# Routing logits of the next layer from transposed rows on TensorE instead of multiply-reduces on VectorE

## What was changed

Every output tile of the first layer is transposed on TensorE (`turn_output`), copied by VectorE to `yT`, and multiplied by the gate matrix on TensorE (`next_gates`); VectorE copies the eight logits out. The multiply-reduces on VectorE and the broadcast copy of the gate matrix that they read are gone. "Up" starts when the high half of its input is there and runs the products with the low half last; "down" does the same. The copy of the next row indices (`src_now`) moves from VectorE to GpSimd. Buffers are laid out anew in SBUF, which is not shown.

```diff
                         pool.wait_ge(src_ready, 1)
                         row_no = src_list[:, j:j + 1]
                     else:
+                        pool.wait_ge(gathered, j * 16)
+                        g.tensor_copy(src_now[:, 0:1], src_list[:, bass.ds(j, 1)]).then_inc(src_ready, 1)
                         pool.wait_ge(src_ready, j - (STATIC - 2))
                         row_no = src_now[:, 0:1]
...
                         act.wait_ge(y_stored, j * 16)
                         if layer == 0:
-                            act.wait_ge(l_step, j * (E + 1))
+                            act.wait_ge(y_tr, j)
...
-                            act.dma_start(wg2[:, :, :], w_gate2_t.rearrange("(o e) d -> o e d", o=1).to_broadcast(
-                                [P, E, DM])).then_inc(wg_in, 16)
...
-                    act.wait_ge(y_tr, 1)
-                    a.activation(hid[:, 0:DM], psum[:, 4, :], ACT.Copy).then_inc(y_tr_ev, 1)
...
-                def next_rows(j):
-                    w.tensor_copy(src_now[:, 0:1], src_list[:, bass.ds(j, 1)]).then_inc(src_ready, 1)
...
-                def next_logits(j, experts):
-
-                    if layer == 1:
-                        return
-                    dve.wait_ge(y_ev, j + 2)
-                    done = j * (E + 1) + experts[0]
-                    for i, e in enumerate(experts):
-                        if i >= 2:
-                            dve.wait_ge(l_step, done + i - 1)
-                        w.tensor_tensor_reduce(psum[:, 6 + i % 2, :], y_sb[:, :], wg2[:, e, :], 1.0, 0.0, ALU.mult,
-                                               ALU.add, l_now[:, e:e + 1]).then_inc(l_step, 1)
-                    dve.wait_ge(l_step, done + len(experts))
-                    if experts[-1] == E - 1:
-                        w.tensor_copy(logits[:, bass.ds(j, 1), 0:E], l_now[:, :].unsqueeze(1)).then_inc(l_step, 1)
-                        dve.wait_ge(l_step, done + len(experts) + 1)
+                def y_turned(j):
+
+                    dve.wait_ge(y_tr, j + 1)
+                    w.tensor_copy(yT[:, :], psum[:, 6, :]).then_inc(y_tr_ev, 1)
+
+                def next_logits(j):
+
+                    dve.wait_ge(next_mm, j + 1)
+                    w.tensor_copy(logits[:, bass.ds(j, 1), 0:E], psum[:, 7, 0:E].unsqueeze(1)).then_inc(next_ev, 1)
...
                 def tile(j, last=False):
                     if not last:
-                        dve.wait_ge(gathered, (j + 2) * 16)
-                        if not isinstance(j, int):
-                            next_rows(j + 2)
                         x_in_out(j + 1)
-                    if not isinstance(j, int):
-                        next_logits(j - 2, LATER)
+                    gated = layer == 0 and not isinstance(j, int)
+                    if gated:
+                        y_turned(j - 2)
                     hT_out(j)
+                    if gated:
+                        next_logits(j - 2)
                     if last:
-                        next_logits(j - 1, range(E))
                         return
-                    next_logits(j - 1, FIRST)
                     split_after(0, j)
                     split_after(1, j - 1)
 
-                if layer == 0:
-                    dve.wait_ge(wg_in, 48)
                 tile(1)
                 with dve.Fori(2, NTILE - 1) as j:
                     with dve.If(j < rest + 2):
                 tile(rest + 2, last=True)
                 if layer == 0:
                     restart_at_tiles(NTILE)
-                    dve.wait_ge(last_logits, 1)
-                    chain.link(w.tensor_copy(logits[:, bass.ds(rest + 2, 1), 0:E], psum[:, 0, 0:E].unsqueeze(1)))
+                    for j in (rest + 1, rest + 2):
+                        y_turned(j)
+                        next_logits(j)
+                    dve.wait_ge(next_ev, rest + 3)
...
                 def up(j, slot, split):
 
                     pe.wait_ge(lo_done[0], split * HALF_PIECES)
-                    pe.wait_ge(x_inT_ev, j + 1)
+                    pe.wait_ge(x_split, j + 1)
 
                     def products(at):
 
-                        for i in range(KD):
-                            for x, ws in ((x_hi, (w_hi, w_lo)), (x_lo, (w_hi,))):
-                                for wt in ws:
-                                    for c in range(2):
-                                        o = at + i * F + c * 512
-                                        ins = m.matmul(psum[:, c, :], x[:, i, :], wt[:, o:o + 512],
-                                                       start=(i == 0 and x is x_hi and wt is w_hi),
-                                                       stop=(i == KD - 1 and x is x_lo))
+                        for c in range(2):
+                            for i in range(KD):
+                                o = at + i * F + c * 512
+                                for wt in (w_hi, w_lo):
+                                    m.matmul(psum[:, c, :], x_hi[:, i, :], wt[:, o:o + 512],
+                                             start=(i == 0 and wt is w_hi), stop=False)
+                        pe.wait_ge(x_inT_ev, j + 1)
+                        for c in range(2):
+                            for i in range(KD):
+                                o = at + i * F + c * 512
+                                ins = m.matmul(psum[:, c, :], x_lo[:, i, :], w_hi[:, o:o + 512], start=False,
+                                               stop=(i == KD - 1))
                         ins.then_inc(h_mm, 1)
 
                     in_slot(slot, products)
                 def down(j, slot, split):
                     pe.wait_ge(lo_done[1], split * HALF_PIECES)
                     pe.wait_ge(y_ev, j + 1)
-                    pe.wait_ge(hT_lo, j + 1)
+                    pe.wait_ge(hT_hi, j + 1)
 
                     def products(at):
                         for i in range(KF):
                             o = at + W1_SIZE + i * DM
-                            for x, wt in ((hid_hi, w_hi), (hid_hi, w_lo), (hid_lo, w_hi)):
-                                ins = m.matmul(psum[:, 5, :], x[:, i, :], wt[:, o:o + DM],
-                                               start=(i == 0 and x is hid_hi and wt is w_hi),
-                                               stop=(i == KF - 1 and x is hid_lo))
+                            for wt in (w_hi, w_lo):
+                                m.matmul(psum[:, 5, :], hid_hi[:, i, :], wt[:, o:o + DM],
+                                         start=(i == 0 and wt is w_hi), stop=False)
+                        pe.wait_ge(hT_lo, j + 1)
+                        for i in range(KF):
+                            o = at + W1_SIZE + i * DM
+                            ins = m.matmul(psum[:, 5, :], hid_lo[:, i, :], w_hi[:, o:o + DM], start=False,
+                                           stop=(i == KF - 1))
                         ins.then_inc(y_mm, 1)
 
                     in_slot(slot, products)
+
+                def turn_output(j):
+                    pe.wait_ge(y_ev, j + 2)
+                    for i in range(KD):
+                        ins = m.transpose(psum[:, 6, i * P:(i + 1) * P], y_sb[:, i * P:(i + 1) * P], ident[:, :])
+                    ins.then_inc(y_tr, 1)
+
+                def next_gates(j):
+                    pe.wait_ge(y_tr_ev, j + 1)
+                    if not isinstance(j, int):
+                        pe.wait_ge(next_ev, j)
+                    for i in range(KD):
+                        ins = m.matmul(psum[:, 7, 0:E], yT[:, i * P:(i + 1) * P], wg2_cols[:, i, :], start=(i == 0),
+                                       stop=(i == KD - 1))
+                    ins.then_inc(next_mm, 1)
 
...
                 transpose_hidden(0)
                 up(1, slot, split)
 
-                with pe.Fori(1, NTILE - 1) as j:
+                def tile(j):
+                    slot, split, slot_next, split_next = (slot_of(j - 1), split_before(j - 1), slot_of(j + 1),
+                                                          split_before(j + 1))
+                    gated = layer == 0 and not isinstance(j, int)
+                    transpose_in(j + 1)
+                    if gated:
+                        turn_output(j - 2)
+                    down(j - 1, slot, split)
+                    transpose_hidden(j)
+                    if gated:
+                        next_gates(j - 2)
+                    up(j + 1, slot_next, split_next)
+
+                tile(1)
+                with pe.Fori(2, NTILE - 1) as j:
                     with pe.If(j < rest + 2):
-                        slot, split, slot_next, split_next = (slot_of(j - 1), split_before(j - 1), slot_of(j + 1),
-                                                              split_before(j + 1))
-                        transpose_in(j + 1)
-                        down(j - 1, slot, split)
-                        transpose_hidden(j)
-                        up(j + 1, slot_next, split_next)
```

(59 more changed lines are left out.)

## The program it belongs to

```python
def moe(x, w_gate, w1, w2):            # x [2304, 512], 8 experts, F = 1024
    logits = x @ w_gate
    e_idx = argmax(logits, axis=1)
    probs = softmax(logits)
    for e in range(8):
        mask = e_idx == e
        h = maximum(x[mask] @ w1[e], 0.0)
        out[mask] = gate_w[mask, None] * (h @ w2[e])   # layer 1: also times a sigmoid output gate
x = attention(q, k, v)
x = moe(x, ...)      # first layer
return moe(x, ...)   # second layer
```

## The kernel as it stood

| | |
|---|---|
| time, median of 3 runs | 844.0 us (839.35 to 845.44) |
| the profiled execution | 840.69 us, span 838.5 us |
| TensorE (PE) busy | 759.5 us, 91% |
| VectorE (DVE) busy | 500.9 us, 60% |
| ScalarE (ACT) busy | 349.1 us, 42% |
| GpSimd (POOL) busy | 179.1 us, 21% |

### One profiled run, no edit

The page is one execution under the profiler, slowest core; times in us unless marked ns, Lnnn a source line. Parts: engine busy times, 40 slices in busy tenths (PEclk is TensorE's granted clock), DMA queues, the critical chain, the costliest instruction groups (busy, mean ns, idle before and its releaser), DMA issues.

```text
span 838.5 us, 16454 instructions
## 1 busy us (share of the span) xinstructions
PE 759.5 (91%) x5039; PEld 624.4 (74%) x5040; DVE 500.9 (60%) x984; ACT 349.1 (42%) x466; POOL 179.1 (21%) x203
## 2 busy tenths in 40 slices
PE   4589888888999999999989997899999999999993
PEld 3468677678788777887767876768888888888872
DVE  5667667636775877878888866851344542465200
ACT  3355554434244353534454345012445444456211
POOL 1464574421011111111111110001121121121111
PEclk9988899967999999999999998989999999999998
DMA  9988632282681644445555440241444731652110
GB/s 176 188 163 195 133 94 68 68 307 96 213 326 38 212 163 138 151 137 186 190 177 197 136 141 26 96 144 38 130 155 138 235 138 46 226 192 89 38 38 15
DMA packets 101285, 118.14 MB, mean 141 GB/s; under 512 B 63231, under 2 KB 67839, under 8 KB 101120
## 3 DMA queue, kind: packets, MB, share of 16 engines
q1 hardware_dynamic: 90256, 88.22, 36.1%
q0 software_dynamic: 7200, 22.55, 7.4%
q10 hardware_dynamic: 3792, 6.87, 2.3%
HBM read 100.58 MB, written 18.09 MB: 142 GB/s over the span
## 4 chain that ended last, share of the span: by engine, by line
PE 51%; DVE 18%; issue 11%; ACT 6%; POOL 4%; DVEq 3%; ACTq 2%; SPq 2%; DMA 1%; POOLq 0%
PE psum L1220 18%; PE psum L1197 18%; DVE w_lo L780 4%; DVE psum L942 4%; ACT w_hi L592 3%; PE psum L1207 3%; POOL prob L418 2%; PE psum L1124 2%; PE psum L1034 2%; PE psum L1182 1%; DVE l_now L942 1%; PE psum L1101 1%; SPq L315 1%; ACTq L626 1%; DVE x_lo L925 1%
## 5 line engine op out<-in xcount | busy, mean ns | idle before, releaser
L780 DVE TENSOR_TENSOR w_lo<-staged,w_hi 128x1024 f32 (+1 forms) x128 | 148.1, 1220 | 38.4 <-ACT w_hi L592 37.3
L1220 PE MATMUL psum<-w_hi,hid_hi 128*128 128x512 f32 x352 | 142.2, 404 | 7.7 <-DVE hid_lo L931 6.4
L1220 PE MATMUL psum<-w_hi,hid_lo 128*128 128x512 f32 x352 | 138.3, 393 | 0.0
L1220 PE MATMUL psum<-w_lo,hid_hi 128*128 128x512 f32 x352 | 137.7, 391 | 0.0
L931 DVE TENSOR_TENSOR hid_lo<-psum,hid_hi 128x1024 fp32r<-128x1024 f32 x44 | 53.9, 1225 | 128.9 <-ACT hid_hi L637 126.8
L1197 PE MATMUL psum<-w_hi,x_hi 128*128 128x512 f32 x352 | 115.2, 408 | 15.7 <-DVE x_lo L925 15.4
L592 ACT ACTIVATE w_hi<-staged 128x1024 f32 (+1 forms) x128 | 124.6, 1049 | 10.2 <-issue 10.2
L637 ACT ACTIVATE hid_hi<-psum 128x1024 fp32r<-128x1024 f32 x44 | 45.2, 1026 | 193.1 <-PE psum L1207 193.1
L942 DVE CUSTOM_DVE_ANT_0 psum<-y_sb,wg 128x512 f32<-128x512 f32 x168 | 110.7, 721 | 4.1 <-issue 4.1
L1197 PE MATMUL psum<-w_lo,x_hi 128*128 128x512 f32 x352 | 111.3, 398 | 0.0
L1197 PE MATMUL psum<-w_hi,x_lo 128*128 128x512 f32 x352 | 111.1, 397 | 0.0
(11 more groups left out here) (180 smaller groups left out, 980.1 us busy)
## 6 DMA issues: line engine op xcount, KB each, us to landing
staged<-in_moe_w SPq DMA_DIRECT2D x128, 512.0 KB, 5.1
y_rows<-y_sb POOLq DMA_DIRECT2D x22, 256.0 KB, 2.3
v<-in_v SPq DMA_DIRECT2D x8, 576.0 KB
x_rows<-x_out ACTq DMA_DIRECT2D x18, 256.0 KB, 2.9
q_raw<-in_q SPq DMA_DIRECT2D x16, 256.0 KB, 5.0
k_raw<-in_k SPq DMA_DIRECT2D x16, 256.0 KB, 4.9
v_win<-in_v SPq DMA_DIRECT2D x28, 140.0 KB
wg<-in_w_gate_t ACTq DMA_DIRECT2D x1, 2048.0 KB, 9.7
```

The costliest lines, as they stand in the source:

```text
L780: w.tensor_tensor(w_lo[:, at], staged[:, c * PIECE:(c + 1) * PIECE], w_hi[:, at].bitcast(F32), ALU.subtract).then_inc(lo_done[half], 1)
L1220: ins = m.matmul(psum[:, 5, :], x[:, i, :], wt[:, o:o + DM], start=(i == 0 and x is hid_hi and wt is w_hi), stop=(i == KF - 1 and x is hid ...
```

## A guess before measuring

The prediction took TensorE to become the only limit of the first layer's loop. From 844 us, +24 - 17 - 1.5, about +5 us, was given as 848 us, between 837 and 856.

## On the chip

New time over old: 1.0062, so slower.

The changed kernel takes 848.26 us (median of 13 runs, 843.89 to 851.21), the kernel before in the same comparison 842.01 (837.63 to 847.12). The ratio is 1.0062, with a 95% interval of 1.0038 to 1.0087: 3 to 7 us slower, about 5.2. The profiled execution after took 843.89 us (span 842.2), that before 840.69 (span 838.5).

A forecast was written before the change was run, and what follows sets the result against it.

The forecast's parts named there:

- TensorE's 17 us of stalls: First layer's tile loop: TensorE idles 13.3 us for x_lo and 3.8 for hid_lo behind VectorE's multiply-reduces; nearly all should go.
- the relief: First layer's loop: taking 110.7 us of multiply-reduces off VectorE, counted with the new product order as -17 and -1.5 us.
- The price: First layer's tiles: added transposes and gate products on TensorE, 1.25 us a tile, 19 tiles in full, 24 us.
- The other side: First layer's tiles: eight gate products take about 0.4 us back to back, addition 15 us, kernel near 839 us.
- About 1.5 us won outside the loop: Outside 262 to 560 us: about 1.5 us gained, since 2.6 of "down"'s 6.4 us wait for hid_lo lie there.
- earlier gathers, splits and stores win nothing: First layer's loop: ScalarE and GpSimd start this work earlier, with no gain once TensorE is full.
- The sum, +5 us: Whole kernel: +24 for added TensorE work, -17 and -1.5 for ended waits, about +5 us.

## Looking back

### Why the prediction was right

The main cause: moving the logits to TensorE gives every tile of the first layer about 1.3 us more work on an engine that then has no gap left, and this costs more than the stalls that it ends. With the order of the products and the index copy changed and only the logits left on VectorE, the first layer's tiles took 303.2 us and the kernel 839.05; with the logits moved as well 310.9 us and 848.26. The move costs 7.7 us of that stretch net of the stalls that it ends, and the new order of the products gives about 3 back there.

- That TensorE's 17 us of stalls come from VectorE's multiply-reduces, and go with them: right. Before, TensorE waited 13.8 us for x_lo and 3.8 us for hid_lo in the first layer; after, it waits for neither. With the logits moved and the old order of products kept, 2.1 us of waits for x_lo were left and none for hid_lo. The prediction named the new order of the products beside the relief as what ends the stalls; the runs give the loop's stalls to the relief. With the order alone the waits moved to the gathered rows (9.7 us) and the output eviction (5.8 us), and the stretch fell by only 3.1 us. With the index copy on GpSimd as well it fell no further (303.2 for 303.1 us). The reason, as the trace of a tile that splits weights shows it, is a ring between VectorE and ScalarE, 14.6 us long, for 12.4 us of work on TensorE: the eviction waits for the logits, the high half of the weights for the eviction, the low half for the high half, the next logits for the low half. Whether the ring could be opened with the logits left on VectorE stays open.
- The price, put at 1.25 us a tile and 19 tiles, 24 us: right. A tile takes 13.73 us with the logits and 12.41 without, in the second layer of the same kernel; 19 x 1.32 = 25 us. With the transposes and the gate products done twice the stretch grew by a further 26.7 us, so none of it is hidden.
- The other side, that eight products with eight columns each would take 0.4 us together: wrong. They take 0.82 us, 0.10 each, about as much as the transposes with 128 columns (0.11 each). The Trainium skill ("TensorE: Matmul & The Clock Gate", LDWEIGHTS (loading the stationary operand)) has the load of the stationary operand go with its own columns; its formula gives about 107 ns for 128 of them. Eight loads would be 0.85 us, an estimate from that page; the trace's 0.82 is near it, though no run here changed the stationary operand to show that the load is the cause.
- About 1.5 us won outside the loop: half of it. The last "down" of the second layer waited 2.6 us for hid_lo before; now it waits 1.9 us for ScalarE's eviction of the tile before, which stands behind the high half in ScalarE's queue. The second layer became 0.7 us shorter.
- That earlier gathers, splits and stores win nothing once TensorE is full: not contradicted, and not shown alone. The index copy on GpSimd won nothing (303.2 for 303.1 us), but with the logits still on VectorE.
- The sum, +5 us: the ratio gives +5.2 (3.2 to 7.3). The closeness is in part luck. The terms add up to 5.5, and 844 + 5.5 is 849.5 and not 848; the measured 848.26 us stands beside 842.01, and not 844, for the kernel before. The price was about 1 us too low and the relief about 3: the first layer's tiles grew by 4.8 us for some 25 us of added work, so by this count about 20 went, not 17. A stall cost more than its wait: one tile before took 16.16 us, 3.75 over a clean one, with a wait of 1.97 us and a granted clock of 0.89. Against this, the second layer won only 0.7 us, and between the layers the profiled run lost 1.7 us, which was not foreseen (below).

The table of busy times would have misled. VectorE was busy 60% of the span and TensorE 91%, and yet VectorE, with ScalarE, set the pace of the first layer's tiles that split weights. Even from 213 to 505 us it was busy only 79% of the time (230.7 of 292 us). The Trainium skill ("Perfetto Trace Analysis", Identifying the Most-Contended Engine) says of VectorE that its share of busy time is a fair measure of how near it is to its limit; here 79% did not show the limit, since the rest of its time was in part spent waiting for ScalarE, which waited for it.

### What to carry to other kernels

Before work is moved from an engine that stalls the busiest one onto the busiest one, compare the stalls that can end (here waits of 17.6 us) with the work that arrives (here 19 x 1.3 us): if the busiest engine has no other gap, the difference is the first estimate (here 7 us, for 4.8 in the trace), and it is too high where a stall costs more than its wait. A wait that disappears when an order is changed is not yet time won; look whether the ring behind it became shorter, or only the place changed where it shows. Do not price a small matmul by its moved columns: with a full 128 x 128 stationary operand, a gate product with 8 of them took 0.10 us here and a transpose with 128 took 0.11.

### What the runs showed of the hardware

- Between the layers TensorE idles for short stretches (the output eviction, then the copy of the last transposed rows), and matmuls that compute nothing keep it busy behind the last gate products. In the profiled run after, the granted clock behind them was 0.54, thus mostly at the lower of the two levels (1.2 GHz), for 0.76 before; the 30 matmuls took 6.42 us in place of 5.22. They stand in TensorE's queue ahead of the routing product, whose last input VectorE had made by 526.93 and which started at 529.26. From the gate products to that start it was 7.60 us, for 5.97 before. After:

```profile
521.70:529.20 7.50, 7.50 (x38) 7.50 (x39) 3.26 (x9) 2.62 (x4) 0.00 (x0) 0.54 0.10 37
...
526.36 0.57 DVE L803 TENSOR_TENSOR_SCAN so_far<-restart,onehot 128x200 f32<-128x200 f32 x1
...
523.00 6.42 PE L1105 MATMUL psum<-ones,earlier 128*128 128x128 f32 x30
529.26 0.50 PE L1131 MATMUL psum<-onehot,earlier 128*128 128x200 f32 x2
```

Before:

```profile
519.00:526.00 7.00, 6.98 (x45) 6.98 (x46) 3.28 (x9) 4.00 (x5) 0.00 (x0) 0.76 0.11 40
...
519.93 5.22 PE L1124 MATMUL psum<-ones,earlier 128*128 128x128 f32 x30
524.99 0.50 PE L1150 MATMUL psum<-onehot,earlier 128*128 128x200 f32 x2
```

(In the rows by stretch the columns behind the stretch are its length and the busy time of TensorE, its weight loads, VectorE, ScalarE and GpSimd; the granted clock, the share of DMA and GB/s end the row.) It is no fixed price of the moved logits: with the logits moved and the old order of products the clock there was 0.76, the 30 matmuls took 5.22 us and the stretch between the layers 37.1 us. Why the clock fell at another place was not tried.
